# First tile of a scan and two-FFN kernel: sequence A one group ahead of sequence B, first unit in two halves

## What was changed

The change is confined to the first tile and what leads to it.

- TensorE (first_slots, plain_slot): both A blocks of group 1 are done between the A blocks and the B blocks of group 0; the FILL matmuls are gone, WARM is 24. The products of group 0 are issued by halves, each half waiting for its own operand alone. In slot g the order is then: C11 of g + 1, outputs C11 of g, C22 of g, outputs C22 of g - 1, C21 of g + 1, outputs C21 of g, C12 of g, outputs C12 of g - 1.
- The two early blocks of group 1 have banks and buffers of their own (y_ps and part).
- ACT, DVE and POOL do their calls in a new order; the counts that semaphores are compared with follow from two lists (made, used).
- The first scan unit is done in two halves of 224 columns. ACT does their tanh; their gate moves from ACT to DVE (first_half).
- SP's queue: the load of lower_bound (bound) leaves it for ACT's queue, load_wi(1) goes ahead of the last two first units, and every later load_wo goes one place ahead.

```diff
-WARM = 34
+WARM = 24
...
-FIRST_DONE = {C11: 1, C21: 2, C22: 3, C12: 4}
-FILL = 12
+FIRST_BLOCKS = [(0, C11), (0, C21), (1, C11), (1, C21), (0, C22), (0, C12)]
+FIRST_OUTPUTS = [(0, C11), (0, C21)]
+for _g in range(1, GROUPS - 1):
+    FIRST_BLOCKS += [(_g + 1, C11), (_g, C22), (_g + 1, C21), (_g, C12)]
+    FIRST_OUTPUTS += [(_g, C11), (_g - 1, C22), (_g, C21), (_g - 1, C12)]
+FIRST_BLOCKS += [(GROUPS - 1, C22), (GROUPS - 1, C12)]
+FIRST_OUTPUTS += [(GROUPS - 2, C22), (GROUPS - 2, C12)] + [(GROUPS - 1, c) for c in (C11, C22, C21, C12)]
...
+    def made(q, c):
+        return FIRST_BLOCKS.index((q, c)) + 1 if isinstance(q, int) and q < GROUPS else 4 * q + c + 1
+
+    def used(q, c):
+        return FIRST_OUTPUTS.index((q, c)) + 1 if isinstance(q, int) and q < GROUPS else 4 * q + c + 1
+
+    def made_ago(g, c):
+
+        if c in (C11, C21):
+            return None if g < 2 else (0 if g == 2 else g - 1, c)
+        return None if g == 0 else (g - 1, c)
...
+        def plain_bank(g, c):
+            if g == 1 and c in (C11, C21):
+                return y_ps[:, (C11, C21).index(c), 1, :W_FIRST]
+            return {C11: p_ps[:, :W_FIRST], C22: q_ps[:, :W_FIRST], C21: x_ps[:, 0, :W_FIRST], C12: x_ps[:, 1, :W_FIRST]}[c]
+
+        def plain_full(g, c):
+            if g == 1 and c in (C11, C21):
+                return part[:, 0, (C11, C21).index(c), :W_FIRST]
+            return full[:, c, :W_FIRST]
...
-                if i == 0:
-                    sp.dma_start(bound[:, :], lower_bound).then_inc(bound_in, 16)
...
             first_unit(0)
             first_unit(1)
             load_wi(0)
+            load_wi(1)
             first_unit(2)
             first_unit(3)
-            load_wi(1)
             load_wo(0)
             load_wi(2)
             load_wo(1)
             load_unit(1, 0)
             load_unit(1, 1)
             load_wo(2)
+            load_wo(3)
             load_wi(3)
-            load_wo(3)
+            load_wo(4)
             load_wi(4)
             load_unit(1, 2)
-            load_wo(4)
+            load_wo(5)
             load_wi(5)
             load_unit(1, 3)
-            load_wo(5)
+            load_wo(6)
             load_wi(6)
             load_unit(2, 0)
-            load_wo(6)
+            load_wo(7)
             load_wi(7)
             load_unit(2, 1)
-            load_wo(7)
...
+            def plain_outputs(g, c):
                 for k in range(2):
-                    hi, lo = weights[k]
-                    i = inputs[k]
-                    nc.tensor.matmul(bank, hi, x_hi[:, i, :W_FIRST], start=k == 0, stop=False)
-                    nc.tensor.matmul(bank, hi, x_lo[:, i, :W_FIRST], start=False, stop=False)
-                    mm = nc.tensor.matmul(bank, lo, x_hi[:, i, :W_FIRST], start=False, stop=k == 1)
-                mm.then_inc(plain_done, 1)
+                    if g == 0 and c == C22:
+                        pe.wait_ge(full_ready, made(1, (C11, C21)[k]))
+                    outputs(0, g, c, k, W_FIRST)
             def warm(count):
                 for _ in range(count):
                     nc.tensor.matmul(y_ps[:, 1, 1, :], zeros[:, :P], zeros[:, :], start=True, stop=True)
+            def first_slots():
+                pe.wait_ge(plain_w_ready, 1)
+                pe.wait_ge(x_ready, 1)
+                plain_half(0, C11, 0)
+                plain_half(0, C21, 0)
+                pe.wait_ge(x_ready, 2)
+                plain_half(0, C11, 1)
+                plain_half(0, C21, 1)
+                pe.wait_ge(plain_w_ready, 2)
+                plain_block(1, C11)
+                plain_block(1, C21)
+                pe.wait_ge(x_ready, 3)
+                plain_half(0, C22, 0)
+                plain_half(0, C12, 0)
+                pe.wait_ge(x_ready, 4)
+                plain_half(0, C22, 1)
+                plain_half(0, C12, 1)
+                plain_outputs(0, C11)
+                plain_outputs(0, C21)
+
             def plain_slot(g):
-                pe.wait_ge(plain_w_ready, g + 1)
-                if g == 0:
-                    pe.wait_ge(x_ready, 2)
-                    plain_block(g, C11)
-                    plain_block(g, C21)
-                    warm(FILL)
-                    pe.wait_ge(x_ready, 4)
-                    plain_block(g, C22)
-                    plain_block(g, C12)
-                else:
-                    for c in (C11, C22, C21, C12):
-                        plain_block(g, c)
-                        outputs(0, g - 1, c, 0, W_FIRST)
-                        outputs(0, g - 1, c, 1, W_FIRST)
+                if g + 1 < GROUPS:
+                    pe.wait_ge(plain_w_ready, g + 2)
+                    plain_block(g + 1, C11)
+                    plain_outputs(g, C11)
+                plain_block(g, C22)
+                plain_outputs(g - 1, C22)
+                if g + 1 < GROUPS:
+                    plain_block(g + 1, C21)
+                    plain_outputs(g, C21)
+                plain_block(g, C12)
+                plain_outputs(g - 1, C12)
...
+                if i == 0:
+                    for lo in (0, HALF):
+                        nc.scalar.activation(
+                            y_out[:, 0, 0, lo:lo + HALF], y_out[:, 0, 0, lo:lo + HALF], ACT.Tanh, scale=0.5
+                        ).then_inc(half_squash_ready, 1)
+                    return
...
             def plain_slot(g):
-                if g >= 1:
-                    round_g(0, g - 1, C12, W_FIRST)
-                    sum_w_round(g - 1)
-                plain_bend(g, C11)
                 if g + 1 < GROUPS:
-                    plain_w_round(g + 1)
+                    plain_bend(g + 1, C11)
+                plain_round_g(g - 1, C12)
+                sum_w_round(g - 1)
+                if g == 7:
+                    x_round(1, X11)
+                plain_bend(g, C22)
+                if g + 1 < GROUPS:
+                    plain_round_g(g + 1, C11)
+                    wo_round(g + 1)
+                    plain_bend(g + 1, C21)
+                if g == 7:
+                    x_round(1, T2)
+                    x_round(1, X21)
+                plain_round_g(g, C22)
+                if g + 2 < GROUPS:
+                    plain_w_round(g + 2)
+                if g == 7:
+                    x_round(1, T3)
+                plain_bend(g, C12)
+                if g + 1 < GROUPS:
+                    plain_round_g(g + 1, C21)
+                if g == 7:
+                    x_round(1, T1)
                 if g in (1, 2, 3, 4):
                     squash(1, g - 1)
                     forget_gate(1, g - 1)
-                round_g(0, g, C11, W_FIRST)
-                wo_round(g)
-                plain_bend(g, C22)
-                round_g(0, g, C22, W_FIRST)
-                plain_bend(g, C21)
-                if g == 7:
-                    x_round(1, X11)
-                    x_round(1, T2)
-                round_g(0, g, C21, W_FIRST)
-                if g == 7:
-                    x_round(1, X21)
-                    x_round(1, T3)
-                plain_bend(g, C12)
-                if g == 7:
-                    x_round(1, T1)
...
+            act.dma_start(bound[:, :], lower_bound).then_inc(bound_in, 16)
             first_squash(0)
-            first_forget_gate(0)
             first_squash(1)
             first_forget_gate(1)
             plain_w_round(0)
             first_x_round(X11, 0, 0)
+            plain_w_round(1)
+            first_x_round(X21, 2, 1)
             first_squash(2)
-            first_x_round(X21, 2, 1)
             first_forget_gate(2)
             first_squash(3)
             first_forget_gate(3)
+            plain_bend(0, C11)
             first_x_round(X12, 1, 2)
+            plain_bend(0, C21)
+            wo_round(0)
+            plain_bend(1, C11)
             first_x_round(X22, 3, 3)
-            for g in range(GROUPS):
+            plain_round_g(0, C11)
+            plain_w_round(2)
+            plain_round_g(0, C21)
+            plain_bend(1, C21)
+            wo_round(1)
+            plain_bend(0, C22)
+            plain_round_g(1, C11)
+            plain_bend(0, C12)
+            plain_round_g(1, C21)
+            plain_round_g(0, C22)
+            for g in range(1, GROUPS):
...
+            def first_half(n):
+                lo = n * HALF
+                half_gate = y_out[:, 0, 0, lo:lo + HALF]
+                half_drive = full[:, 0, lo:lo + HALF]
+                dve.wait_ge(half_squash_ready, n + 1)
+                nc.vector.tensor_scalar(
+                    half_gate, half_gate, gate_scale[:, 0:1], gate_shift[:, 0:1], ALU.mult, ALU.add
+                ).then_inc(half_gate_ready, 1)
+                dve.wait_ge(half_gate_ready, n + 1)
+                dve.wait_ge(first_x_in[0], 16)
+                nc.vector.scalar_tensor_tensor(
+                    out=half_drive, in0=half_gate, scalar=1.0, in1=half_drive, op0=ALU.subtract, op1=ALU.mult
+                ).then_inc(half_drive_ready, 1)
```

(87 more changed lines are left out.)

117 lines of the change are left out of this document (71 added, 46 removed).

## What the kernel has to compute

```python
sig = 1 / (1 + exp(-f_logit))                 # x, f_logit: (2, 6080, 256)
f = lower_bound + (1 - lower_bound) * sig
for t in range(6080):
    h = f[:, t] * h + (1 - f[:, t]) * x[:, t];  y[:, t] = h
h1 = y.reshape(12160, 256) @ w_in1            # 256 -> 2048
z = (h1 - tanh(h1)) @ w_out1                  # 2048 -> 256
h2 = z @ w_in2
out = maximum(0.01 * h2, h2) @ w_out2
```

## Baseline

| | us |
|---|---|
| median of 3 runs (1988.08 to 1988.46) | 1988.1 |
| the profiled execution, its own time | 1988.08 |
| its span, first to last instruction | 1986.3 |
| first matmul of real work starts at | 11.10 |
| first matmul of the second tile starts at | 103.60 |
| mean granted TensorE clock over the span | 0.997 |

### One profiled run, no edit

One profiled execution on the slowest core, in us unless ns is written; L12 is line 12 of the kernel. 1 busy time (PEld: TensorE's weight loads), 2 busy tenths in 40 slices (PEclk: granted clock), 3 DMA queues, 4 the chain that ended last, 5 costly groups with the idle time before them and its releaser, 6 DMA issues.

```text
span 1986.3 us, 28715 instructions
## 1 busy us (share of the span) xinstructions
PE 1969.9 (99%) x8710; PEld 1632.2 (82%) x8710; DVE 1586.6 (80%) x2481; ACT 1247.8 (63%) x2205; POOL 39.6 (2%) x69
## 2 busy tenths in 40 slices
PE   8999999999999999999999999999999999999999
PEld 6888888888888888888888888888888888888887
DVE  6788888888888888888788777787777877878776
ACT  5577777777777777777665455554555545545454
POOL 1200000000000000000110000000000000000000
PEclk9999999999999999999999999999999999999999
DMA  3210110101101011011021010110101101011000
GB/s 122 64 51 22 54 43 21 53 32 42 42 21 63 23 41 42 21 69 40 21 75 40 6 43 1 42 42 0 42 0 42 42 0 42 0 42 42 0 21 21
DMA packets 38216, 71.14 MB, mean 36 GB/s; under 512 B 3360, under 2 KB 5920, under 8 KB 38176
## 3 DMA queue, kind: packets, MB, share of 16 engines
q1 hardware_dynamic: 38176, 70.66, 10.5%
HBM read 45.75 MB, written 24.90 MB: 36 GB/s over the span
## 4 chain that ended last, share of the span: by engine, by line
PE 96%; DVE 2%; ACT 1%; issue 0%; DMA 0%; SPq 0%; ACTq 0%; DVEq 0%
PE y_ps L346 17%; PE y_ps L347 17%; PE y_ps L348 17%; PE x_ps L336 8%; PE x_ps L337 8%; PE x_ps L338 8%; PE q_ps L336 4%; PE q_ps L337 4%; PE q_ps L338 4%; PE p_ps L336 2%; PE p_ps L337 2%; PE p_ps L338 2%; DVE g_lo L878 1%; DVE full L914 0%; DVE raw L782 0%
## 5 line engine op out<-in xcount | busy, mean ns | idle before, releaser
L619 ACT CAST g_hi<-full 128x512 fp32r<-128x512 f32 (+1 forms) x768 | 473.0, 616 | 265.3 <-DVE full L872 106.6
L878 DVE TENSOR_TENSOR g_lo<-full,g_hi 128x512 fp32r<-128x512 f32 (+1 forms) x768 | 508.1, 682 | 139.0 <-ACT g_hi L619 134.8
L346 PE MATMUL y_ps<-g_hi,wo_hi 128*128 128x512 f32 (+1 forms) x1536 | 597.2, 389 | 8.8 <-DVE wo_lo L906 8.8
L348 PE MATMUL y_ps<-g_hi,wo_lo 128*128 128x512 f32 (+1 forms) x1536 | 595.8, 388 | 0.0
L347 PE MATMUL y_ps<-g_lo,wo_hi 128*128 128x512 f32 (+1 forms) x1536 | 595.7, 388 | 0.0
L576 ACT COPY part<-x_ps 128x512 f32<-128x512 f32 (+1 forms) x552 | 319.5, 579 | 237.8 <-PE x_ps L338 232.8
L346 PEld LDWEIGHTS y_ps<-g_hi,wo_hi 128*128 128x128 f32 x1536 | 288.9, 188 | 70.5 <-issue 10.6
L348 PEld LDWEIGHTS y_ps<-g_hi,wo_lo 128*128 128x128 f32 x1536 | 289.0, 188 | 57.2
L347 PEld LDWEIGHTS y_ps<-g_lo,wo_hi 128*128 128x128 f32 x1536 | 289.1, 188 | 56.8
L336 PE MATMUL x_ps<-x_hi,wi_hi 128*128 128x512 f32 (+1 forms) x736 | 286.6, 389 | 0.0
L337 PE MATMUL x_ps<-x_lo,wi_hi 128*128 128x512 f32 (+1 forms) x736 | 285.7, 388 | 0.0
(11 more groups left out here) (95 smaller groups left out, 1790.8 us busy)
## 6 DMA issues: line engine op xcount, KB each, us to landing
gate<-f_logit SPq DMA_DIRECT2D x44, 256.0 KB, 2.7
drive<-x SPq DMA_DIRECT2D x44, 256.0 KB, 2.9
y<-y_out SPq DMA_DIRECT2D x22, 512.0 KB, 2.8
raw<-y SPq DMA_DIRECT2D x22, 512.0 KB, 4.4
out<-y_out SPq DMA_DIRECT2D x21, 512.0 KB, 2.8
wi_stage<-w_in SPq DMA_DIRECT2D x16, 256.0 KB, 3.3
wo_stage<-w_out SPq DMA_DIRECT2D x16, 256.0 KB, 2.8
y_out<-f_logit SPq DMA_DIRECT2D x4, 224.0 KB, 4.6
```

Of the source, the lines that this page charges most:

```text
L346: nc.tensor.matmul(bank, hi, g_hi[:, g % 2, c, :W], start=start, stop=False, skip_group_check=True)
L348: return nc.tensor.matmul(bank, lo, g_hi[:, g % 2, c, :W], start=False, stop=stop, skip_group_check=True)
L619: nc.scalar.copy(g_hi[:, g % 2, c, :W], full[:, c, :W]).then_inc(g_hi_ready, 1)
L878: nc.vector.tensor_tensor(g_lo[:, par, c, :W], full[:, c, :W], g_hi[:, par, c, :W].bitcast(F32), ALU.subtract).then_inc(g_split, 1)
```

## Measured

The edit saved 0.91% of the run time.

| | us |
|---|---|
| before, median | 1988.1 |
| changed kernel, median of 4 (1969.5 to 1970.95) | 1969.8 |
| ratio, with its 95% interval | 0.9909 [0.9892, 0.9926] |
| forecast, and its range | 1971.0 (1968.3 to 1976.5) |

What follows compares the result with a forecast made beforehand. TensorE, 99% busy, was taken as the bound, with only the first tile's waits to recover. 10.45 + 73.0 + 2.4 + 0.8 = 86.65 for the second tile's start against 103.60; 1988.1 - 17.0 = 1971.1, stated as 1971.0, range 1968.3 to 1976.5.

Steps and rivals of the forecast that it cites:

- the wait for X22: First slots: X22's difference on DVE ready at 17.1, behind other steps, with TensorE wanting it at 16.6; wait 0.5 us.
- g_lo of (0, C11): First slots: outputs C11 of group 0 wait for this DVE result, ready at 19.3 against 18.3; 1.0 us.
- g_lo of (1, C11): First slots: the next g_lo on DVE, near 23.4 against 23.0 wanted; wait 0.4 us.
- wi 3: Slot 1: this weight load lands at 30.7, its parts are ready at 32.4 against 31.9; wait 0.5 us.
- slower pace: First tile: some 240 matmuls at 0.206 us each, adding 0.8 us to the sum.
- The steps on the slots: One 9.75 us slot walked on each engine: slack 5 us everywhere, DVE and ACT fit, no TensorE waits in slots 2 to 7.
- The idle gap after fewer zeros: Start: warm-up ends near 9.0, the array is idle 1.4 us, shorter than 1.98 before the clock's fall; costed at nothing.
- 4.7 us for three: Kernel before, first tile: three half-clock stretches after waits, eight matmuls lost in each, 1.6 us each time.
- The wait in every slot: Rival, 14%: tanh behind a rounding waiting for its load; 1.5 us later loads cost about 1 us a slot, 1977.
- The early fall of the clock: Rival, 12%: clock falls once or twice after the shorter warm-up or near 18 to 21, 1.6 us each; 1972 to 1974.3.
- Everything fitting in the first slots: Rival, 12%: only 0.5 of the 2.4 us is lost and the earlier x counts in full; 1968.9, down to 1968.2.
- POOL's share: Slots: by the full exclusion rule, about 0.46 us four times a slot on DVE, sum about 1 us worse.

Runs made afterwards that it cites:

- the two executions that stood 2.3 and 2.4 us: Changed kernel with load_wi(3) to load_wi(7) also waiting for wo_split of the group before, 1982.6 us; changed kernel with lower_bound back on SP's queue, 1971.3 us.
- the clock kept up: Kernel before, with nine matmuls on zeros after the C11 block of groups 2 to 5, where TensorE waits: 1987.0 us, ratio 0.9997.
- the one with the later rounding: Changed kernel with ACT's plain_w_round(1) moved behind first_x_round(X21): 1969.6 us, the changed kernel on the same chip 1970.0.

## Review

### Why the prediction was right, and where it was not

**The sum.** Forecast 1971.0, measured 1969.8; second tile forecast at 86.65, found at 87.04. Term by term: the first real matmul at 10.45 (10.37); the wait for X22 0.5 (1.09); for g_lo of (0, C11) 1.0 (0.46); for g_lo of (1, C11) 0.4 (0.2, in the restart at 23.70); for wi 3 0.5 (none); no wait in slots 2 to 7 and none at the second tile (none); slower pace, 0.8 us for 240 matmuls (some 300 matmuls, 1.2 us). The four uncertain waits were 2.4 us together and came out at 1.8, with 0.3 us more for each restart, which the sum left out. That single waits missed by half and their sum held is in part luck. The steps on the slots held in the changed kernel's trace. The idle gap after fewer zeros held there too (0.8 us, no fall of the clock), but not in the two executions that stood 2.3 and 2.4 us. The profiled second tile is 0.4 us later than forecast, and the rest of that execution took 1883.9 us where the kernel before took 1884.5; together they give 1970.95, the forecast. That the median is 1.2 us below is within the spread of the runs of this kernel (1.45 us).

**The start.** For the move of bound the prediction allowed x 0.45 us at most; x landed 1.3 to 1.4 us earlier. Little of that reached TensorE: the second unit's loads held its drive term till 7.21, and its scan began at 7.87 where it began at 8.06 before. What the halves and the move bring the median is under the noise: the start by itself, in the old order, saved nothing.

**The cause was only half of it.** The prediction put TensorE's waits down to "a queue on DVE that began with blocks TensorE had finished only just before", and took the age of the blocks for the remedy. With the old order and DVE's scan work moved, 8.3 of the 18 us come back. The step that failed is the reading of the queue behind the wait for wo_lo: the list named wo_lo, the last to arrive, and what had made it late was 3.6 us of DVE standing at the drive term. That the time came out right all the same is luck in this one respect: the change moves the drive term too, and the prediction did not count on that. The rest goes to the new order as a whole; moving wo_split in the old order took the waits off TensorE and at most 1 us off the kernel. That the lead is needed for this rest is likely but not shown, as X11's parts were never moved in the old order. The zeros between the A and B blocks (2.4 us, now 1.1 of waiting) are part of that rest; how it divides further was not tried.

**The clock was over-priced.** "4.7 us for three" is what the slow matmuls took, not what the kernel lost. With the clock kept up, the second tile came 1.4 us earlier and the time did not change measurably. The forecast does not suffer from this, as its sum counts the changed kernel's terms up and takes nothing off for the clock. A slowdown of an engine that would wait next is paid only in part.

**The rivals.** The wait in every slot is real and sets in at about 1.9 us of delay to the weights' load; the changed kernel stays on the near side. (For a load 1.5 us later the prediction put the excess at about 1 us a slot; by its own terms, 9.6 and 0.5 to 0.8 for POOL against 9.75, it is 0.4 to 0.7.) The early fall of the clock happened in two of the kernels above, not in the changed one, and cost 0.6 us at most where the prediction had up to 1.6. Everything fitting in the first slots did not happen: X22 alone took 1.1 us. The extra 1 us over the slots for POOL's share did not come. Steps do grow beside POOL's, g_lo to as much as 0.77 us in place of 0.62 and wo_split to 0.95 in place of 0.68, and TensorE did not see it. One slot of the changed kernel:

```profile
36.17 1.28 DVE L899 TENSOR_TENSOR_SCAN raw<-gate,carry,drive 128x512 f32<-128x512 f32 x1
...
36.44 1.26 POOL L1185 TENSOR_TENSOR wi_stage<-wi_stage 128x128 f32<-128x128 f32 x1 [6.51 <-PE q_ps L468]
...
37.67 0.47 POOL L1186 TENSOR_TENSOR wi_stage<-wi_stage 128x128 f32<-128x128 f32 x1
...
38.09 0.85 POOL L1188 TENSOR_TENSOR wi_stage<-wi_stage 128x128 f32<-128x128 f32 x1
...
38.54 0.95 DVE L1023 TENSOR_TENSOR wo_lo<-wo_stage,wo_hi 128x512 fp32r<-128x512 f32 x1
```

The lengths look as if each step had waited for the other's to end: POOL's addition of 36.44 ends 0.25 us after the scan, wo_split 0.55 us after POOL's addition of 38.09. A DVE step that meets POOL's midway then loses no more than what is left of it (0.40 us here, of which wo_split lost 0.27), and not the 0.46 us of a whole addition that the prediction charged four times a slot for the rule in full. No run tested this by itself.

No version beats the changed kernel by more than the spread of its runs; the one with the later rounding is level with it.

### What to carry to other kernels

When the list of waits names what arrived last, look in the same list for the longest wait of the engine that made it: an instruction early in its queue that waits for a third engine delays all behind it, and moving that instruction, with what follows from it, to the place where its input is ready may be half the gain. Where two helpers pass each block back and forth between them, their chain can be the bound even if neither is full, as it was in the old order; a lead of one group is a way to give it room. When a new wait turns up after such a move, ask of it, too, what stands ahead in the queue. Do not add the price of a clock fall to that of the waits around it; try what is left when one of the two is taken away.

### What the runs showed of the hardware

Matmuls of 128x448 on fp32 data, each with its own weight load, ran at one of two paces, 0.2025 or 0.2067 us from start to start, both at a granted clock of 1.00, for tens of microseconds at a time. The pace changed only where TensorE started again after a stop, sometimes one as short as 0.2 us, and the same stop left either pace in two kernels. Over the 304 matmuls from 24 us on it makes 1.2 us. POOL's 128x128 additions and DVE's steps on two tiles in SBUF were longer side by side: 0.46 to as much as 1.3 us for POOL's, 0.68 to 0.95 for wo_split. A load of 1 KB issued on SP's queue ahead of x of the first unit made x land 3.6 us after its issue and 1.3 us later in all; issued on ACT's queue it left x at 2.8 us. A scan of 224 columns took 0.62 or 0.69 us and one of 448 1.09, so that halving one costs about 0.2 us.
